# Product banks in rotation, PReLU by the negative part, tile by tile, in a two-layer FFT and MoE kernel

## The diff under test

The partial sums of the four tiles are no longer all kept in SBUF: the last sum of each tile is written over a product in its own PSUM bank. The seven products of a unit go around the four banks in rotation, which carries on from unit to unit. PReLU was relu(h) - alpha * relu(-h), with two relus on ACT; it is now h + (1 - alpha) * relu(-h), with one. Relu, PReLU, rounding and low part of the last two tiles, which were done as one block, are done tile by tile. At the start, the first unit's products are issued earlier, ahead of the last two steps of the first layer; the stores of x1 and of the outputs move behind the unit's other work.

```diff
@@ -60,6 +60,7 @@
 W_SETS = ["a11", "a12", "a22", "s1", "s3", "s2", "s4"]
 X_ROWS = ["b11", "b21", "b22", "t1", "t3", "t2", "t4"]
 TILES = [(1, 1), (0, 0), (0, 1), (1, 0)]
+TILE_IN = [7, 2, 3, 4]
 
 
 def build(nc, x_tiles, x_half, moe_w_in, moe_w_out, moe2_w_in, moe2_w_out, alpha_cols, feat_dft, two_eye, t1, t2, t3, out_t):
@@ -130,9 +131,9 @@
         gh4 = at("gh4", GH_AT, [P, 4, ROW], F32R)[:, :, 0:N]
         gl4 = at("gl4", GL_AT, [P, 4, ROW], F32R)[:, :, 0:N]
         g4 = at("g4", OPA_AT + 16320, [P, 4, N], F32)
-        h4 = at("h4", OPA_AT + 4032, [P, 4, N], F32)
+        h3 = at("h3", OPA_AT + 4032, [P, 3, N], F32)
         p1_sb = at("p1_sb", OPA_AT + 2016, [P, N], F32)
-        assert 4032 + 4 * N * 4 <= 12288
+        assert 4032 + 3 * N * 4 <= 16320
 
 
         W_AT = [W2_AT + 8192 * i for i in range(4)] + [XS_AT, PQ_AT, PQ_AT + 8192]
@@ -352,6 +353,11 @@
             return [(blk, a, w, *(t[:, 3 * b + c, 2 * i + k, o:o + w] for k, t in enumerate((pq, pq_raw))),
                      pq[:, 3 * b + c, 2 * i + 1, o:o + w])
                     for blk in range(2) for c, o, a, w in cut(BLOCK_AT[blk], BLOCK_W[blk])]
+
+        def product_bank(u, p):
+
+
+            return ps[:, (7 * u + list(PRODUCTS).index(p) + pair_at(STEPS1 - 2)) % 4, 0:N]
 
         def half_last(n):
 
@@ -605,22 +611,22 @@
 
                 n, fp = divmod(u, HF)
                 w, x = PRODUCTS[p]
-                bank = {1: 0, 6: 1, 5: 2, 7: 3, 2: 0, 3: 1, 4: 2}[p]
                 wh, wl = (w7[w][:, i, fp * P:(fp + 1) * P] for i in range(2))
                 xh, xl = (xr[n % 2][x, i][:, :] for i in range(2))
-                return three(pe, ps[:, bank, 0:N], wh, wl, xh, xl, True, True)
+                return three(pe, product_bank(u, p), wh, wl, xh, xl, True, True)
 
             def products_a(u):
 
                 n, fp = divmod(u, HF)
                 if u == 0:
-                    pe.wait_ge(h_done, STEPS1)
                     pe.wait_ge(w7_lo, 2 * len(W_SETS))
                 if fp == 0:
                     pe.wait_ge(xr_lo, len(X_ROWS) * (n + 1))
                 for i, p in enumerate((1, 6, 5, 7)):
-                    if u and i < 3:
-                        pe.wait_ge(comb, 7 * u - 2 + i)
+                    if u:
+                        pe.wait_ge(g_done, 4 * (u - 1) + i + 1)
+                    else:
+                        pe.wait_ge(h_done, STEPS1 - 1 + i // 2)
                     product(u, p).then_inc(prod_a, 1)
 
             def products_b(u):
@@ -641,13 +647,13 @@
                     pe.wait_ge(stage_lo, WO2_ITEM + 1 + WO2_ORDER.index(f // 2))
                 if fp == 0 and k < 2:
                     pe.wait_ge(x1_done[sg] if n == 0 else out_done[sg], NC1 if n == 0 else n)
-                pe.wait_ge(gh_done, STEPS1 + 3 * u + min(k, 2) + 1)
+                pe.wait_ge(gh_done, STEPS1 + 4 * u + k + 1)
                 out = [ps[:, 4 + 2 * sg + ft, 0:N] for ft in range(2)]
                 for ft in range(2):
                     wh, wl = (wo2[:, f, i, ft * P:(ft + 1) * P] for i in range(2))
                     pe.matmul(out[ft], wh, gh4[:, k, :], start=fp == 0 and k < 2, stop=False)
                     pe.matmul(out[ft], wl, gh4[:, k, :], start=False, stop=False)
-                pe.wait_ge(gl_done, STEPS1 + 3 * u + min(k, 2) + 1)
+                pe.wait_ge(gl_done, STEPS1 + 4 * u + k + 1)
                 for ft in range(2):
                     ins = pe.matmul(out[ft], wo2[:, f, 0, ft * P:(ft + 1) * P], gl4[:, k, :],
                                     start=False, stop=fp == HF - 1 and k >= 2)
@@ -694,10 +700,10 @@
                 second1(g - LAG)
                 if g in JOB_AFTER:
                     job(JOB_AFTER[g])
+            products_a(0)
             second1(STEPS1 - 2)
-            products_a(0)
+            products_b(0)
             second1(STEPS1 - 1)
-            products_b(0)
             for u in range(1, UNITS):
                 products_a(u)
                 second2(u - 1, 0)
@@ -812,22 +818,19 @@
                 act.wait_ge(prod_a, 4 * u + 1)
                 if u:
                     act.wait_ge(comb, 7 * u - 2)
-                act.copy(p1_sb[:, :], ps[:, 0, 0:N]).then_inc(p1_done, 1)
+                act.copy(p1_sb[:, :], product_bank(u, 1)).then_inc(p1_done, 1)
 
             def relu(u, k):
 
-                act.wait_ge(comb, 7 * u + (3, 5, 7)[k])
-                act.wait_ge(gl_done, STEPS1 + max(3 * (u - 1) + k + 1, 0))
-                ks = slice(k, k + 1 if k < 2 else 4)
-                act.activation(g4[:, ks, :], h4[:, ks, :], ACT.Relu)
-                act.activation(h4[:, ks, :], h4[:, ks, :], ACT.Relu, scale=-1.0).then_inc(relu_done, 1)
+                act.wait_ge(comb, 7 * u + k + 4)
+                act.wait_ge(gl_done, STEPS1 + max(4 * (u - 1) + k + 1, 0))
+                act.activation(g4[:, k, :], product_bank(u, TILE_IN[k]), ACT.Relu, scale=-1.0).then_inc(relu_done, 1)
 
             def split_g_hi(u, k):
 
-                act.wait_ge(g_done, 3 * u + k + 1)
-                act.wait_ge(mm2, STEPS1 + max(4 * (u - 1) + (k + 1 if k < 2 else 4), 0))
-                ks = slice(k, k + 1 if k < 2 else 4)
-                act.copy(gh4[:, ks, :], g4[:, ks, :]).then_inc(gh_done, 1)
+                act.wait_ge(g_done, 4 * u + k + 1)
+                act.wait_ge(mm2, STEPS1 + max(4 * (u - 1) + k + 1, 0))
+                act.copy(gh4[:, k, :], g4[:, k, :]).then_inc(gh_done, 1)
 
             def store_x1_minus(c):
                 act.wait_ge(mm2, NF * (c + 1))
@@ -886,12 +889,11 @@
                 copy_p1(u)
                 if u:
                     split_g_hi(u - 1, 2)
-                if u == 0:
-                    store_x1_minus(NC1 - 1)
-                relu(u, 0)
+                    split_g_hi(u - 1, 3)
                 if 1 <= u <= 3:
                     split_hi(WO2_ITEM + 2 * u)
                     split_hi(WO2_ITEM + 2 * u + 1)
+                relu(u, 0)
                 split_g_hi(u, 0)
                 if n + 1 < NC1 and 2 <= fp <= 5:
                     xr_round(n + 1, 2 * (fp - 2))
@@ -899,10 +901,14 @@
                 if n + 1 < NC1 and 2 <= fp <= 4:
                     xr_round(n + 1, 2 * (fp - 2) + 1)
                 relu(u, 2)
+                relu(u, 3)
                 split_g_hi(u, 1)
-                if fp == 0 and n:
+                if u == 0:
+                    store_x1_minus(NC1 - 1)
+                elif fp == 0:
                     store_out(n - 1)
             split_g_hi(UNITS - 1, 2)
+            split_g_hi(UNITS - 1, 3)
             store_out(NC1 - 1)
             act.wait_ge(mm2, half_last(NC1 - 1))
             act.wait_ge(out_dma[0], 16 * (NC1 - 1))
@@ -1083,7 +1089,7 @@
             ab_low(6)
             ab_low(7)
             dve.wait_ge(alpha_in, 16)
-            dve.tensor_scalar(neg_alpha[:, :], alpha_sb[:, :], -1.0, None, ALU.mult).then_inc(alpha_done, 1)
+            dve.tensor_scalar(less_alpha[:, :], alpha_sb[:, :], -1.0, 1.0, ALU.mult, ALU.add).then_inc(alpha_done, 1)
             t1_sums(0, "p")
             t1_sums(0, "q")
             t1_low(0, "p")
@@ -1135,27 +1141,27 @@
             def half_sum(u, i):
 
 
-                bank, dst, other = [(1, 3, None), (2, 2, 3), (3, 0, 2), (3, 3, 3), (0, 1, None), (1, 2, 2), (2, 3, 3)][i]
+
+                p, other = [(6, None), (5, 0), (7, 0), (7, 1), (2, None), (3, 1), (4, 2)][i]
                 if i < 4:
                     dve.wait_ge(prod_a, 4 * u + min(2 + i, 4))
                 else:
                     dve.wait_ge(prod_b, 3 * u + i - 3)
-                if i == 0:
+                if i in (0, 4):
                     dve.wait_ge(p1_done, u + 1)
-                    dve.wait_ge(g_done, 3 * u)
-                elif i != 4:
-                    dve.wait_ge(comb, 7 * u + (None, 1, 2, 2, None, 3, 4)[i])
-                add = p1_sb[:, :] if other is None else h4[:, other, :]
-                dve.tensor_tensor(h4[:, dst, :], ps[:, bank, 0:N], add, ALU.add).then_inc(comb, 1)
+                if u or i:
+                    dve.wait_ge(comb, 7 * u + (-1, 1, 1, 3, 3, 3, 3)[i])
+                add = p1_sb[:, :] if other is None else h3[:, other, :]
+                bank = product_bank(u, p)
+                dve.tensor_tensor(h3[:, i, :] if i < 3 else bank, bank, add, ALU.add).then_inc(comb, 1)
 
             def prelu(u, k):
 
-                dve.wait_ge(relu_done, 3 * u + k + 1)
-                for i in range(k, k + 1 if k < 2 else 4):
-                    f = u % HF + HF * TILES[i][0]
-                    ins = dve.scalar_tensor_tensor(out=g4[:, i, :], in0=h4[:, i, :], scalar=neg_alpha[:, f:f + 1],
-                                                   in1=g4[:, i, :], op0=ALU.mult, op1=ALU.add)
-                ins.then_inc(g_done, 1)
+
+                f = u % HF + HF * TILES[k][0]
+                dve.wait_ge(relu_done, 4 * u + k + 1)
+                dve.scalar_tensor_tensor(out=g4[:, k, :], in0=g4[:, k, :], scalar=less_alpha[:, f:f + 1],
```

(26 more changed lines are left out.)

## The computation

```python
X = np.fft.fft(np.fft.fft(x, axis=1), axis=2).real     # x: (2, 3008, 256)
t = X.reshape(6016, 256)
h = t @ w_in                                           # 256 -> 2048
t = (h * (1.0 / (1.0 + np.exp(-h)))) @ w_out           # 2048 -> 256
h = t @ w_in2
g = np.maximum(h, 0.0) + alpha * np.minimum(h, 0.0)    # alpha: one value per column of h
out = g @ w_out2
```

## Baseline

| what | before |
|---|---|
| median of 3 runs, us | 983.73 (983.24 to 983.78) |
| profiled execution, its own time, us | 984.17 |
| its span in the profile, us | 982.3 |
| granted TensorE clock, share of full | 0.995 |
| PE busy, us (share of the span) | 955.1 (97%) |
| DVE busy | 688.5 (70%) |
| ACT busy | 629.2 (64%) |
| POOL busy | 602.0 (61%) |
| chain that ended last, share of the span | PE 40%, DVE 32%, ACT 14%, issue 12% |

### Its profile

One profiled execution on the slowest core, in us unless ns is written; L12 is line 12 of the kernel. 1 busy time (PEld: TensorE's weight loads), 2 busy tenths in 40 slices (PEclk: granted clock), 3 DMA queues, 4 the chain that ended last, 5 costly groups with the idle time before them and its releaser, 6 DMA issues.

```text
span 982.3 us, 11683 instructions
## 1 busy us (share of the span) xinstructions
PE 955.1 (97%) x4042; PEld 750.3 (76%) x4042; DVE 688.5 (70%) x969; ACT 629.2 (64%) x903; POOL 602.0 (61%) x356
## 2 busy tenths in 40 slices
PE   8999999999999999999899999999999999999997
PEld 4578887888888888887677787787777777777885
DVE  6779974645545555446878878787778878887774
ACT  2566655667676666666666667666766676666664
POOL 0197543559879687674875566466657646764443
PEclk9999999999999999999999999999999999999998
DMA  9412100000200301003000200020020002001001
GB/s 354 197 54 64 42 1 1 35 30 22 85 1 22 127 1 41 2 0 106 22 1 1 84 1 1 11 74 0 1 85 1 1 0 85 1 1 43 0 1 43
DMA packets 19407, 40.33 MB, mean 41 GB/s; under 512 B 1770, under 2 KB 15124, under 8 KB 18324
## 3 DMA queue, kind: packets, MB, share of 16 engines
q1 hardware_dynamic: 19252, 39.55, 11.5%
q0 software_dynamic: 96, 0.03, 0.0%
HBM read 27.20 MB, written 12.37 MB: 40 GB/s over the span
## 4 chain that ended last, share of the span: by engine, by line
PE 40%; DVE 32%; ACT 14%; issue 12%; POOL 1%; DMA 1%; DVEq 0%; POOLq 0%; SPq 0%; ACTq 0%
DVE h L1149 14%; DVE g L1156 12%; ACT h L823 8%; PE ps L600 8%; PE ps L596 8%; PE ps L597 8%; PE ps L345 4%; PE ps L346 4%; PE ps L347 4%; ACT g L822 4%; PE ps L544 2%; DVE h_sb L1106 1%; DVE x_tile L928 1%; POOL gl L1276 1%; PE ps L528 1%
## 5 line engine op out<-in xcount | busy, mean ns | idle before, releaser
L1276 POOL TENSOR_TENSOR gl<-g,gh 128x502 fp32r<-128x502 f32 x144 | 220.7, 1533 | 209.1 <-ACT gh L830 208.9
L1253 POOL TENSOR_TENSOR gl<-g_sb,gh 128x1004 fp32r<-128x1004 f32 x96 | 211.4, 2202 | 122.2 <-ACT g_sb L784 120.2
L1156 DVE SCALAR_TENSOR_TENSOR g<-h,neg_alpha,g 128x502 f32<-128x502 f32 x192 | 198.6, 1055 | 89.5 <-ACT h L823 88.6
L1106 DVE SCALAR_TENSOR_TENSOR h_sb<-n_all,a,v_sb 128x502 f32<-128x502 f32 x96 | 81.3, 847 | 144.3 <-ACT v_sb L849 144.3
L830 ACT CAST gh<-g 128x502 fp32r<-128x502 f32 x144 | 107.6, 747 | 99.2 <-DVE g L1156 99.2
L648 PE MATMUL ps<-gh,wo 128*128 128x502 f32 x384 | 151.9, 395 | 11.7 <-ACT out_sb L843 7.4
L1149 DVE TENSOR_TENSOR h<-ps,h 128x502 f32<-128x502 f32 x240 | 154.0, 675 | 10.4 <-DVE h L1149 0.5
L822 ACT ACTIVATE g<-h 128x502 f32<-128x502 f32 x144 | 109.9, 764 | 69.4 <-DVE h L1149 59.5
L649 PE MATMUL ps<-gh,wo 128*128 128x502 f32 x384 | 149.6, 390 | 0.0
L596 PE MATMUL ps<-gh,wo 128*128 128x502 f32 x384 | 148.5, 387 | 1.0 <-DVE x L1096 0.8
L597 PE MATMUL ps<-gh,wo 128*128 128x502 f32 x384 | 148.0, 385 | 0.0
(11 more groups left out here) (120 smaller groups left out, 1638.4 us busy)
## 6 DMA issues: line engine op xcount, KB each, us to landing
x_tile<-x_tiles SPq DMA_DIRECT2D x6, 1024.0 KB, 13.8
x_rows<-x SPq DMA_DIRECT2D x6, 1004.0 KB, 5.7
out_t<-out_sb SPq DMA_DIRECT2D x11, 502.0 KB, 3.0
x_raw_b<-x_rows SPq DMA_DIRECT2D x18, 251.0 KB, 4.0
stage<-moe_w_out SPq DMA_DIRECT2D x16, 256.0 KB, 4.5
n_parts<-n_rows SPq DMA_DIRECT2D x5, 502.0 KB, 3.5
w_sb<-moe_w_in SPq DMA_DIRECT2D x4, 512.0 KB, 8.2
stage<-moe_w_in SPq DMA_DIRECT2D x8, 256.0 KB, 4.9
```

The source lines that it names most:

```text
L1156: ins = dve.scalar_tensor_tensor(out=g4[:, i, :], in0=h4[:, i, :], scalar=neg_alpha[:, f:f + 1], in1=g4[:, i, :], op0=ALU.mult, op1=ALU.add)
L1253: pool.tensor_tensor(gl[g % 2][:, :, :], g_sb[g % 2][:, :, :], gh[g % 2][:, :, :].bitcast(F32), ALU.subtract).then_inc(gl_done, 1)
L1276: pool.tensor_tensor(gl4[:, ks, :], g4[:, ks, :], gh4[:, ks, :].bitcast(F32), ALU.subtract).then_inc(gl_done, 1)
```

## Timing with the edit

The edit saved 4.4% of the run time.

The kernel after takes 940.06 us (median of 4 runs, 939.92 to 942.12) beside 983.75 us for the kernel before on the same chip (983.24 to 984.35): a ratio of 0.956, 95% interval 0.954 to 0.958. The span of the profiled execution went from 982.3 to 938.1 us, 44.2 us less. The forecast was 947 us, in a range of 940 to 961.

What follows compares the result with a forecast made beforehand. The prediction took the round of DVE sums, ScalarE relus and DVE's PReLU to bound the second layer; 36 us from 47 units plus about 2 at the end, less 1 for jitter, gave 37 us: 947 us, range 940 to 961.

Steps and rivals of the forecast that it cites:

- main claim: Second layer: the chain of DVE sums, ScalarE relus and DVE's PReLU, not TensorE, sets the 10.87 us per unit.
- three means: Second layer: one relu fewer per tile, parts per tile without DVE idling before the double PReLU, banks that came free earlier.
- its sum: Whole kernel: 36 us from 47 units going from 10.87 to 10.1, about 2 at the end, less 1: 37 us.
- the forecast's terms: Second layer, per unit: DVE's 7 sums and 4 PReLUs, 7.5 to 8.3 us, plus about 1.2 us for the first relu.
- The price of a PReLU: DVE, second layer: with one operand in PSUM a PReLU takes 0.7 to 0.9 us, for 1.03 us before.
- The new wait: Second layer: a unit's fourth product waits for the last PReLU of the unit before, with some 0.4 us of slack.
- The end: End of the kernel: about 2 us gained, as the last two tiles no longer run as one block.
- the 1 us held back for jitter: Whole kernel: 1 us taken off the summed gain for jitter, leaving 37 us.
- The way to a slower kernel: Second layer: PReLUs of 1.5 us hold the fourth product back, unit 11.3 us, 20 us more, 1004 us; slower 0.03.

## Looking back

### Why the prediction was right

Right in its main claim. Of the three means that it named, one (banks that come free earlier) gave nothing, and the gain was 7 us larger than its sum. The forecast was 947 us (940 to 961); 940.06 us was measured. That is 0.06 us inside the range, less than the runs scatter (939.92 to 942.12), so that it fell inside was partly luck.

**What bounded the second layer.** The forecast said that TensorE didn't, in spite of its 97% busy share, but the round from DVE's sums through ScalarE's relus to DVE's PReLU, on which the next unit's sums wait. That is the main cause of the gain, and it holds. The period, the time from one unit's copy of product 1 on ScalarE to the next unit's, was 10.87 us (a unit is 45 matmuls), and from 460 to 930 us the chain that ended last ran through DVE, ACT and issue and hardly through TensorE; 45 matmuls without gaps take 10.04. In the kernel after, a unit's first sum to its last PReLU takes 8.65 us (the forecast's terms add up to 8.7 to 9.5), and DVE then idles 1.4 us until TensorE has products for it. The period is 10.04 us, the matmuls stand without a gap (450 in 100 us for 420), and TensorE makes up 93% of the chain that ended last, for 40% before. 47 periods of 0.83 us are 39.2 of the 44.2 us that the span lost.

**Which part of the change did it.** No single one was needed, and the forecast, which listed what each takes off, didn't say that. With one relu for two alone, the kernel took 946.1 us; with the last two tiles done tile by tile alone, also 946.1; with both, 942.3; with all but the single relu, 945.3; the whole change 940.1, and the kernel before 983.7. From the end of a unit's last sum to the end of its last PReLU DVE took 4.6 us on average, and 3.3 with either part alone: each takes more than the 0.83 us by which the round exceeded TensorE, and what goes beyond it is hidden behind the matmuls. That is why gains of 38 and 38 us make 42. The banks in rotation, on which the forecast counted too, gave nothing by themselves (983.9 us). With h in PSUM, the rotation and the new order at the start, but two relus and the last two tiles as one block, it is half the gain (963.0 us, period 10.46): the faster PReLUs take 0.85 us off, and 0.5 is lost again, as the first relu waits for a fourth sum. The moved stores of x1 were not tried alone. The diff leaves the stores of the outputs where they stood, although the section on the change says that they move.

**The price of a PReLU.** The forecast took 0.7 to 0.9 us for one with an operand in PSUM, for 1.03 us; it is 0.73 us, and never more than 0.74. The long ones before, up to 1.78 us, ran beside POOL: those with POOL at work for some of the time took 1.15 us on average, those with POOL idle 0.74. The page "SBUF — State Buffer" of the Trainium skill, in its section "Who interferes with whom", says that a DVE instruction with two inputs in SBUF contends with a GpSimd instruction that reads SBUF, and that one with at most one SBUF input does not, outside the 2-port modes. This case's traces agree with both halves: with one tensor in PSUM, 132 of 192 PReLUs lay beside POOL's work and none took longer. The forecast had the right price without this reason. Why about half of the PReLUs beside POOL took 0.74 us all the same, no run here settles.

**The new wait.** The fourth product of a unit now waits for the last PReLU of the unit before; the forecast counted 0.4 us of slack and no cost. The slack is 1.9 us in the steady state. TensorE waited 1.3 us for that PReLU, once, in the second unit. With the second relu back the slack is used up: 20 weight loads waited for it, 8.6 us in all, and that kernel's period is 10.13 us.

**The sum was 7 us too small.** The unit at TensorE's pace was taken as 10.1 us, from 446 matmuls in 100 us of the first layer, which has short gaps of its own (there weight loads wait 1.2 us in three waits); without gaps 450 fit and it is 10.04: 39.2 us for the forecast's 36. The end was put at 2 us and gave 4.1, since the last copy of product 1 is followed by 18.9 us instead of 23.0. Of this, some 2.4 us are the last twelve matmuls of the kernel before, which are 0.42 us apart and not 0.22, and the rest is the block of the last two tiles and the longer round: with tile by tile alone it is 19.2 us, with one relu alone 20.6, and in both the matmuls keep their pace to the end. The first products, issued earlier, bring the first copy 0.9 us forward, which the sum had not; where the layers meet, 52 matmuls now take 11.2 us and not 11.8. And the 1 us held back for jitter was not needed.

**The way to a slower kernel** (PReLUs of 1.5 us from PSUM holding the fourth product back) had no part: 0.73 us.

### What to carry to other kernels

Where a busy engine's period is longer than its work, look for the round of other engines that sets the period, and compare its length with the work: the difference, here 0.83 us of 10.87, is all that any shortening of the round can give, and the cheapest of several shortenings may give nearly all of it. Don't add up gains of parts that shorten the same round, and run each part alone as well as taking each out of the full change: alone, each of two parts here gives nearly the whole gain (946 us), and the full change without one of them hardly loses (945 us without the single relu). Two tiles handed over as one block between two engines cost overlap: DVE idled 0.6 us more per unit here, while ScalarE's relu on both tiles took 1.03 us, for 0.62 on one. And what POOL does beside DVE decides the duration of a DVE instruction that reads two tensors in SBUF, so when work is moved in time, look again at its neighbours.

### What the runs showed of the hardware that was not expected

- The same DVE instruction of 128 x 502 fp32 (two tensors and a scalar per partition) takes 0.73 to 0.75 us with both tensors in SBUF and POOL idle, and up to 1.78 us beside POOL in the kernel before (2.5 us in the one with a single relu and nothing else); with one in PSUM it is 0.73 to 0.74 in all 192 cases, though 132 of them lie beside POOL's work, for 147 before. DVE paid most for the contention, POOL little: its subtraction of one tile took 1.21 us on average with tile by tile alone, 1.30 with one relu and tile by tile, and 1.18 in the kernel after.
- With TensorE at full rows of matmuls for 490 us, the granted clock of the kernel after was 0.999 of 2.4 GHz. For the kernel before it was 0.995. From 970 to 982 us the granted clock was 0.72, and the matmuls from 973 us on, behind two waits of 1.6 and 0.9 us, are 0.42 us apart instead of 0.22, the pace of the lower level (1.2 GHz). This is part of the longer end.
